# Another form for the tails' block of an MLP inside an attention and two-MLP kernel, with W1 splits, border transposes and spatial weights moved

### What is the reference?

```python
x = softmax(rotate(q) @ rotate(k).T / 8) @ v          # (4, 8, 576, 64) -> (4, 576, 512)
x = x + relu(norm(x) * g_ln @ w_ch1) @ w_ch2          # w_ch1 512x2048, w_ch2 2048x512
u, v = split(gelu_tanh(x @ w_in), 2)                  # w_in 512x1024
v_s = einsum('ts,bsd->btd', w_sg, norm(v) * g2) + b_sg[:, None]    # w_sg 576x576
out = x + (u * v_s) @ w_out                           # w_out 512x512
```

### Which lines change?

- The tails' block no longer uses seven products on sums. For each of the 16 hidden tiles there are two groups of three plain matmuls, 512 columns wide (eight products of the old size for a pair of hidden tiles), into two banks. ScalarE writes the high part of relu straight from PSUM, VectorE the low part; ScalarE copies a 512 wide row block of W2 and GpSimd subtracts for its low part. The buffers of lefts and rights are used in turns of three.
- The first products of the hidden layer of the tails alternate between two banks, and block 2's transposes go to four banks of their own.
- W1's tiles 2 and 3 are loaded and split (by GpSimd) in the last rounds of attention, not at the start of block 0.
- At the borders between the other blocks, the transposes stand further apart among the products, and the split of the last one moves into the next block.
- The spatial weights are copied from PSUM by ScalarE into a buffer in SBUF and split there by GpSimd, two instructions for each of the five column groups; TensorE waits for the copy alone before it goes on with the bank.

```diff
+        SQUARES = (0, 2, 3, 4)
+
+        def place(n):
+            return SQUARES.index(n)
+
+        def at_pair(n, g):
+
+            return place(n) * NG + g
+
+        def tail_left(f, x):
+            return lefts[:, f % 3, x, :]
+
+        def tail_right(f, x):
+            at = f % 3 * 2
+            return rights[:, at:at + 2].rearrange("p k x n -> p (k x n)")[:, DM * x:DM * (x + 1)]
+
+        def w2_rows(f):
+            return w2_raw[:, f, :] if f < 2 else w2_rest[:, f - 2, :]
+
+        def fc1_bank(n, f):
+            if is_tails(n) and f >= 2 and f % 2 == 0:
+                return seven_ps[0]
+            return fc1_ps
 
...
+                if is_round(r, PAIRS - 1):
+                    for f in range(2, 4):
+                        sp.wait_ge(w_lo, f - 1)
+                        load_weights(f)
...
+                if is_round(p, PAIRS):
+                    weight_sums(0, 0)
+                    wait_filled(pool, pair(PAIRS - 1), *[(f"G{t}", h) for t in range(NT) for h in range(2)], ("KT", 0))
+                    first_w1(2)
+                    first_w1(3)
...
+            def tail_w_low(f):
+                pool.wait_ge(tail_w_hi, f + 1)
+                nc.gpsimd.tensor_tensor(tail_right(f, 1), w2_rows(f), tail_right(f, 0).bitcast(f32), ALU.subtract).then_inc(tail_w_lo, 1)
+
+            def add_rest(n):
+                pool.wait_ge(y1_done, 4 * place(n) + 1)
                 add_to_y(n, 1, 1, 1, 6)
                 add_to_y(n, 1, 0, 0, 7)
                 add_to_y(n, 0, 1, 1, 8)
+
+            def rights_beside(n, g):
+                weight_sums(n, g)
+                for k in range(3):
+                    right_low(n, g, k)
+                if g == 0 and place(n) >= 2:
+                    add_to_y(n - 1, 1, 1, 0, 2)
+                right_low(n, g, 6)
+                if g == 0 and place(n) >= 2:
+                    add_rest(n - 1)
+
+            def tails_beside():
+                tail_w_low(0)
+                add_to_y(0, 1, 1, 0, 2)
+                tail_w_low(1)
+                add_rest(0)
+                for f in range(2, NF):
+                    tail_w_low(f)
+                    if f == 8:
+                        inverse_std(2)
+
+            for k in (0, 1, 2, 6):
+                right_low(0, 0, k)
+            for n in SQUARES:
+                for g in range(NG):
+                    if (n, g) != (0, 0):
+                        rights_beside(n, g)
+                    if g == 4 and not is_last(n):
+                        inverse_std(n + 1)
+                if n == 0:
+                    tails_beside()
+            add_to_y(NBLK - 1, 1, 1, 0, 2)
+            add_rest(NBLK - 1)
...
+            def spatial_split(c):
+                pool.wait_ge(wsT_raw, c + 1)
+                rows = P if c < NT else TAIL
+                raw = ws_flat[0:rows, c % 3, :]
+                nc.gpsimd.tensor_copy(wsT[0:rows, 0, c, :], raw).then_inc(wsT_hi, 1)
+                pool.wait_ge(wsT_hi, c + 1)
+                nc.gpsimd.tensor_tensor(wsT[0:rows, 1, c, :], raw, wsT[0:rows, 0, c, :].bitcast(f32), ALU.subtract).then_inc(wsT_lo, 1)
 
             for n in range(jobs_tv(B)):
...
+                for c in SPATIAL[n] if n < jobs_tv(1) else ():
+                    spatial_split(c)
...
+            def tail_high(f):
+                act.wait_ge(fc1, NF + f + 1)
+                if f < 3:
+                    act.wait_ge(fc2, SEVEN * (NG - 1) + f + 1)
+                else:
+                    act.wait_ge(tail_fc2, f - 2)
+                nc.scalar.activation(tail_left(f, 0), fc1_bank(1, f)[:, 0:2 * P], ACT.Relu).then_inc(tail_hid_hi, 1)
+
+            def tail_w_high(f):
+                if f < 3:
+                    act.wait_ge(fc2, SEVEN * (NG - 1) + 2 * f + 2)
+                else:
+                    act.wait_ge(tail_fc2, f - 2)
+                nc.scalar.activation(tail_right(f, 0), w2_rows(f), ACT.Copy).then_inc(tail_w_hi, 1)
+
+            def tails_high():
+                copy_fold(0, 0)
+                next_high(0, 3)
+                tail_high(0)
+                tail_w_high(0)
+                copy_fold(0, 1)
+                tail_high(1)
+                tail_w_high(1)
+                tail_w_high(2)
+                for f in range(2, NF):
+                    tail_high(f)
+                    if f + 1 < NF:
+                        tail_w_high(f + 1)
+                for c in range(DC):
+                    xT_high(2, c)
 
             def mlp1():
-                for n in range(NBLK):
+                for n in SQUARES:
                     for g in range(NG):
                         factors(n, g)
                         if is_last(n):
                             mlp2_weights_high(g)
-                for m in range(2):
-                    copy_fold(NBLK - 1, m)
+                    if n == 0:
+                        tails_high()
+                copy_fold(NBLK - 1, 0)
+                next_high(NBLK - 1, 3)
+                next_high(NBLK - 1, 4)
+                copy_fold(NBLK - 1, 1)
...
+            def tail_low(f):
+                dve.wait_ge(tail_hid_hi, f + 1)
+                nc.vector.scalar_tensor_tensor(out=tail_left(f, 1), in0=fc1_bank(1, f)[:, 0:2 * P], scalar=0.0,
+                                               in1=tail_left(f, 0).bitcast(f32), op0=ALU.max, op1=ALU.subtract).then_inc(tail_hid_lo, 1)
+
+            def fold_tails(t):
+                dve.wait_ge(tail_fc2, NF)
+                nc.vector.tensor_tensor(Yt[:, t, :], seven_ps[1 + t][:, :], Yt[:, t, :], ALU.add).then_inc(tail_folded, 1)
...
+            def tails_low():
+                fold(0, 0)
+                next_low(0, 3)
+                for step in range(1, 5):
+                    fold(0, step)
+                tail_low(0)
+                fold(0, 5)
+                fold(0, 6)
+                tail_low(1)
+                fold(0, 7)
+                for f in range(2, NF):
+                    tail_low(f)
+                    if 2 <= f < 2 + NT:
+                        tile_statistics(2, f - 2)
+                    if f == 2 + NT:
+                        mean_variance(2)
+                    if 9 <= f < 9 + NT:
+                        normalise(2, (f - 9,))
+                for c in range(DC):
+                    xT_low(2, c)
 
             def mlp1():
-                for n in range(NBLK):
+                for n in SQUARES:
                     for g in range(NG):
                         factors(n, g)
                         if is_last(n):
...
+            def spatial_tails():
+                dve.wait_ge(wsT_lo, NTT)
+                nc.vector.tensor_copy(wsT[TAIL:P, 0, NT, :], wsT[0:TAIL, 0, NT, :].bitcast(f32)).then_inc(wsT_hi, 1)
+                nc.vector.tensor_copy(wsT[TAIL:P, 1, NT, :], wsT[0:TAIL, 1, NT, :].bitcast(f32)).then_inc(wsT_lo, 1)
...
-                else:
-                    pe.wait_ge(hid_relu, n * NF + f)
+                elif is_tails(n) and f == 2:
+                    pe.wait_ge(folded, FREE_FOLDS[0])
+                elif is_tails(n) and f > 0:
+                    pe.wait_ge(tail_hid_lo, max(f - 1, 1))
+                elif n == 2 and f == 0:
+                    pe.wait_ge(tail_hid_lo, NF)
+                elif f > 0:
+                    pe.wait_ge(hid_relu, place(n) * NF + f)
...
-                if g == 0 and n > 0:
-                    pe.wait_ge(folded, FOLDS * (n - 1) + FREE_FOLDS[k])
+                if g == 0 and n == 2:
+                    if k == 0:
+                        pe.wait_ge(tail_hid_lo, NF - 1)
+                    elif k < 3:
+                        pe.wait_ge(tail_folded, k)
+                    else:
+                        pe.wait_ge(xT_lo, n * DC + k - 2)
+                elif g == 0 and n > 2:
+                    pe.wait_ge(folded, FOLDS * (place(n) - 1) + FREE_FOLDS[k])
                 elif g == 0 and k < 3:
...
-                    steps = [("fc1", 0), 0, ("fc1", 1), 1, ("x", 0), 2, 3, ("x", 1), 4, 5, ("x", 2), 6]
-                elif is_last(n) and g == NG - 1:
-                    steps = [0, ("x", 3), 1, 2, ("tails", 0), 3, 4, 5, 6]
+                    steps = [("fc1", 0), 0, ("fc1", 1), 1, ("x", 0), 2, 3, 4, ("x", 1), 5, 6, ("x", 2)]
+                elif g == NG - 1 and is_last(n):
+                    steps = [0, 1, ("x", 3), 2, 3, ("tails", 0), 4, 5, 6]
                 elif g == NG - 1:
-                    steps = [0, ("x", 3), 1, 2, ("fc1", 0), 3, 4, ("fc1", 1), 5, 6]
+                    steps = [0, 1, ("x", 3), 2, 3, ("fc1", 0), 4, 5, ("fc1", 1), 6]
...
+            def tail_product(f):
+                pe.wait_ge(tail_hid_lo, f + 1)
+                pe.wait_ge(tail_w_lo, f + 1)
+                for t in range(2):
+                    if f == 0:
+                        pe.wait_ge(folded, FREE_FOLDS[1 + t])
+                    for x, w in ((0, 0), (1, 0), (0, 1)):
+                        mm = nc.tensor.matmul(seven_ps[1 + t][:, :], tail_left(f, x)[:, P * t:P * (t + 1)], tail_right(f, w),
```

(63 more changed lines are left out.)

135 lines of the change are left out of this document (75 added, 60 removed).

### What does the profiler show before the change?

How to read it: one execution, slowest core, us unless ns; L and a number is a source line. 1 busy time by engine, 2 the same in 40 slices (tenths; PEclk the granted TensorE clock), 3 DMA queues, 4 the chain that set the end, 5 groups by cost and what they waited for, 6 DMA issues and landing times.

```text
span 983.4 us, 18631 instructions
## 1 busy us (share of the span) xinstructions
PE 928.7 (94%) x6225; PEld 857.4 (87%) x6225; DVE 755.3 (77%) x1231; ACT 566.4 (58%) x1253; POOL 570.0 (58%) x585
## 2 busy tenths in 40 slices
PE   4999999999998999977899999999999899999998
PEld 3999999999997799867699889988888798989897
DVE  4899899999997689888687779869997654563624
ACT  3999999999986455555454655555665231212111
POOL 4989899898842466688586667758884101010100
PEclk9999999999999899988799999999999999999999
DMA  6242332423322232000000000001120001001011
GB/s 169 73 104 73 89 96 67 105 74 87 76 82 73 60 106 70 20 1 1 1 2 1 1 1 2 1 1 44 65 67 1 1 1 43 1 21 34 1 44 54
DMA packets 44875, 44.48 MB, mean 45 GB/s; under 512 B 14016, under 2 KB 34752, under 8 KB 44672
## 3 DMA queue, kind: packets, MB, share of 16 engines
q1 hardware_dynamic: 44368, 43.21, 16.0%
q10 hardware_dynamic: 432, 0.30, 0.1%
HBM read 28.81 MB, written 4.72 MB: 34 GB/s over the span
## 4 chain that ended last, share of the span: by engine, by line
PE 79%; DVE 12%; ACT 3%; issue 2%; POOL 2%; DMA 1%; SPq 0%; ACTq 0%; DVEq 0%; POOLq 0%
PE fc_ps L1986 18%; PE seven_ps L2007 13%; PE ring_ps L1893 7%; PE scores_ps L1829 6%; PE wide_ps L2151 6%; PE wide_ps L2130 5%; PE ring_ps L1840 5%; PE bank_ps L2165 5%; PE bank_ps L2107 4%; DVE hid_sums L1517 3%; PE scores_ps L1822 2%; PE ring_ps L1776 2%; DVE lefts L1529 1%; DVE xT L1421 1%; ACT rights L1107 1%
## 5 line engine op out<-in xcount | busy, mean ns | idle before, releaser
L1986 PE MATMUL fc_ps<-xT,W1s 128*128 128x512 f32 (+1 forms) x960 | 221.5, 382 | 15.3 <-ACT hid L1066 14.6
L1986 PEld LDWEIGHTS fc_ps<-xT,W1s 128*128 128x128 f32 x960 | 170.3, 197 | 46.6 <-ACT hid L1066 13.9
L2007 PE MATMUL seven_ps<-rights,lefts 128*128 128x256 f32 x1512 | 204.2, 288 | 2.8 <-DVE lefts L1529 2.2
L2007 PEld LDWEIGHTS seven_ps<-rights,lefts 128*128 128x128 f32 x1512 | 196.6, 195 | 8.9 <-DVE lefts L1529 2.9
L898 POOL TENSOR_TENSOR rights<-w_rest,rights 128x256 fp32r<-128x256 f32 x105 | 97.7, 933 | 74.9 <-ACT rights L1107 74.9
L1343 DVE TENSOR_REDUCE nmax<-scores_ps 128x1 f32<-128x576 f32 x144 | 106.8, 752 | 17.4 <-PE scores_ps L1829 12.2
L929 POOL TENSOR_TENSOR rstd<-ve,power 128x1 f32<-128x1 f32 x18 | 14.7, 815 | 155.7 <-DVE ve L1684 155.7
L972 ACT ACTIVATE E<-scores_ps,nmax 128x576 f32<-128x576 f32 x128 | 95.7, 749 | 10.6 <-DVE nmax L1343 9.8
L1088 ACT ACTIVATE lefts<-hid_sums 128x256 fp32r<-128x256 f32 (+2 forms) x120 | 54.8, 457 | 78.8 <-DVE hid_sums L1517 71.1
L1352 DVE TENSOR_TENSOR prob_lo<-ring_ps,prob_hi 128x512 fp32r<-128x512 f32 x144 | 95.4, 682 | 2.2 <-ACT prob_hi L986 1.9
L1517 DVE TENSOR_TENSOR hid_sums<-hid 128x256 f32<-128x256 f32 (+1 forms) x80 | 56.6, 707 | 50.9 <-ACT hid L1066 50.4
(11 more groups left out here) (169 smaller groups left out, 2077.6 us busy)
## 6 DMA issues: line engine op xcount, KB each, us to landing
swapped_k<-stack SPq DMA_DIRECT2D x64, 144.0 KB, 2.5
w_raw<-in_w SPq DMA_DIRECT2D x18, 256.0 KB, 2.9
qk_raw<-in_k SPq DMA_DIRECT2D x16, 256.0 KB, 2.7
v_raw<-in_v SPq DMA_DIRECT2D x16, 256.0 KB, 2.7
qk_raw<-in_q SPq DMA_DIRECT2D x15, 256.0 KB, 2.8
w_rest<-in_w SPq DMA_DIRECT2D x7, 512.0 KB, 4.0
out<-out_sb SPq DMA_DIRECT2D x14, 256.0 KB, 2.4
w_raw<-in_win SPq DMA_DIRECT2D x4, 512.0 KB, 3.7
```

Of the source, the lines that this page charges most:

```text
L1986: mm = nc.tensor.matmul(fc1_ps[:, 0:cols], W1s[:, slot1(f), w, c, :], xT[:, x, c, 0:cols], start=first, stop=(c == DC - 1 and x == 1))
L2007: mm = nc.tensor.matmul(seven_ps[k][:, 2 * P * a:2 * P * (a + 1)], lefts[:, k, x, P * a:P * (a + 1)], rights[:, k, w, :], start=(g == 0 an ...
```

### What were the times without the change?

| | before |
|---|---|
| median of 3 runs | 981.69 us (980.41 to 982.06) |
| profiled execution, its own time | 985.15 us |
| its span | 983.4 us |
| TensorE matmul busy | 928.7 us (94%) |
| VectorE busy | 755.3 us (77%) |
| ScalarE busy | 566.4 us (58%) |
| GpSimd busy | 570.0 us (58%) |
| PE share of the chain that ended last | 79% |
| granted TensorE clock, mean | 0.983 of full |

### What was expected?

The prediction took TensorE to bound the kernel almost everywhere except the tails' stretch, which the change should make TensorE-bound too. Gains of 14 + 1 + 3 + 1.5 + 2 = 21.5 us gave 960.5 us, range 954 to 971.

### Faster or slower?

New time over old: 0.9613, so faster.

The changed kernel takes 943.39 us (median of 4 runs, 943.27 to 943.77); the kernel before takes 981.70 us on the same chip. The ratio is 0.9613, with a 95% interval of 0.9596 to 0.9629: 38.3 us faster, where 21.5 us were forecast.

The account below looks back on a forecast made before the run.

Parts of the forecast that it names:

- That TensorE would bound the new block: Tails' block: TensorE becomes the bound, 16 tiles need about 44 us of matmuls, 49 us with some 5 for both borders.
- The bound on GpSimd: Tails' block: GpSimd's 16 subtractions of double width take at most 26 us and, with the adds to Y, stay under 44.
- The length of the old block: Tails' block of the kernel before: said to fill about 63 of the 73 us from 405 to 478 us.
- The block's term of the sum: Tails' block: 14 us gained, from about 63 us for the old block to 49 us for the new one.
- The clock: After the tails' block: about 1 us more gained from TensorE's clock.
- The start of block 0: Start of block 0, TensorE busy 7.1 of 10 us at 0.89: W1 split earlier gives back about 2 us.
- Border transposes and spatial weights: Outside the tails' stretch: some 1.5 us from waits on border transposes, 3 us from the wait for the spatial split.
- The fear that GpSimd's queue would hold up the norms behind the spatial splits: Second MLP: spatial splits on GpSimd hold up its norms, part of the slower case of 986 us.
- The strongest way to a slower kernel: Tails' block: round trips not hidden, a tile over 4 us instead of 2.8, block 68 us, kernel 986 us; slower 0.02.
- The sum: Whole kernel: gains of 14 + 1 + 3 + 1.5 + 2 = 21.5 us, so about 960.5 us.

### Why was the prediction right in its direction and wrong in its size?

**The main cause.** The kernel is 38.3 us faster (981.7 to 943.4 us), and most of it comes from the new form of the tails' block. With the block and the border transposes alone the kernel took 952.1 us, 29.7 us less than before. In the traces the block went from 73.9 to 48.2 us. The old block was held up by VectorE, busy for 63.8 of the 73.9 us, and VectorE was slowed by GpSimd: with only GpSimd's sums and low parts in that block cut to one column, the same VectorE instructions took 42.5 us, the block 57.8 us and the kernel 967.3 us. (GpSimd's own busy time fell as well there, from 57.8 to 21.8 us; TensorE's waits had named it for only 0.4 us.) The new block has far fewer instructions on both engines (VectorE 18.2 us, GpSimd 29.4 us), and TensorE no longer waits. That GpSimd slows VectorE agrees with the Trainium skill, SBUF — State Buffer, "Who interferes with whom", by which a VectorE instruction with two SBUF inputs contends with a GpSimd instruction that reads SBUF, and one with a single SBUF input outside the two-port modes doesn't: here a subtraction of 128 columns with both inputs in SBUF fell from 790 to 292 ns when GpSimd had little to do, and an addition with one input in PSUM stayed at 682 ns. A subtraction of 128 columns in that same run took 0.29 us beside an idle GpSimd and 1.35 us beside its adds of 512 columns.

**That TensorE would bound the new block: right.** Its length was put at 44 us of matmuls by the rate of a steady stretch, 49 with its borders. It took 48.2 us, 47.8 of them busy, one hidden tile every 2.82 us. The bound on GpSimd held as well: an instruction of 512 columns took 1.29 us where twice 823 ns was allowed.

**The length of the old block: the step that failed.** It was put at 63 of the 73 us between 405 and 478 us, without a reason, as if 10 us of that window belonged to the neighbours. The timeline has its first hidden product at 407.2 us and block 2's first at 481.1 us: 73.9 us. The block's term of the sum, 63 - 49 = 14 us, measured 73.9 - 48.2 = 25.7 us. Of the 11.7 us between, 10.9 are the length of the old block and 0.8 that of the new one. (Some 0.7 us of the 25.7 are products of block 0 that the new order puts ahead of the tails' first.)

**The clock: named, and far too small.** It was given 1 us, for the stretch behind the block, and not worked out within it. But the row that was read had a clock of 0.88 from 405 to 478 us (0.87 over the block itself), and a lower clock is time in which TensorE counts as busy: its busy time there fell by 9.5 us (57.3 to 47.8 us) with more columns to pass, and 12 matmuls that take 1.60 us at full clock took 2.40 to 2.76 us shortly after each of the three longest waits for the relu. With the same matmuls as before and only GpSimd's instructions cut to one column, it fell by 7.4 us while the clock rose from 0.87 to 0.97. The 9.5 us are a part of the 25.7, and another 1.5 us lie in block 2 behind it, where the clock was 0.98. Over the whole kernel, a mean clock of 0.983 over 983 us against 1.00 is at most 16.7 us. A stall of TensorE is therefore dearer than its wait: one of 4.7 us put into the new block made it 7.1 us longer (55.3 against 48.2 us), because the pieces behind it ran at 2.93 and 2.53 us in place of 1.60 and 1.55. This agrees with the Trainium skill, TensorE: Matmul & The Clock Gate, "What's actually happening", by which the array's clock is gated by how busy TensorE has been recently.

**The start of block 0: right in kind, too small.** Splitting two tiles of W1 in attention was put at 2 us. Block 0 shortened by 7.5 us in the traces: TensorE's idle time from 7.4 us (96.2 - 88.8) to 2.4 us (88.7 - 86.3), and its clock from 0.96 to 1.00. With that edit alone on the kernel before, block 0 took 88.8 us and the kernel 977.5 us, 4.3 us less by the median. The step that failed was to look at one stretch of 10 us there, which held 2.9 us of idle time, and to take less than that; a second wait of 2.2 us and the slower matmuls behind both (a clock of 0.89, 0.94 and 0.83 in three stretches of 10 us from 310 us on) belonged to it as well.

**Border transposes and spatial weights: about right.** They were put at 1.5 and 3 us. TensorE's wait for the transposes fell from 9.3 to 2.7 us, of which 4.2 us stood in the old tails' block and are counted there; its wait for the spatial split fell from 3.6 to 0.8 us. The stretch that holds both shortened by 5.3 us (214.7 to 209.4); with the spatial weights and W1 split as before it took 212.3 us, so 2.4 us of it are the transposes' and 2.9 us the spatial weights'. The fear that GpSimd's queue would hold up the norms behind the spatial splits didn't come true: TensorE's idle time in the second MLP didn't grow.

**The strongest way to a slower kernel: didn't happen.** Each tile's round trip through ScalarE, VectorE and GpSimd was to show if a tile took over 4 us. It took 2.82 us, and with four additions put into VectorE's queue, which made its next split 3.5 us late, TensorE idled for only 0.25 us. Nor would a block of 68 us have made the kernel slower by itself: the old one took 73.9 us.

**A rival that was tested and fell.** The old block's longest waits (3.3 and 4.6 us) stood beside block 2's statistics and normalising on VectorE. Spread over six steps they left the kernel at 981.0 us (981.8 us before) and the block at 72.3 us, with VectorE still busy for 63.1 of them: where the lumps were put hardly changed what the block lost.

**The sum.** In the traces the spans differ by 41.9 us where 21.5 were forecast; the 20.4 us between are 12.2 in the tails' block with block 2 behind it (27.2 against 15), 5.5 at the start of block 0, 0.8 at the borders and the spatial weights, and 1.9 in attention and the rest of the second MLP, for which nothing was forecast. The medians differ by 38.3 us, 3.6 us less, because the traced execution of the kernel before took 985.2 us against its median of 981.7. (The forecast of 960.5 us is also 0.3 us off its own sum: 981.7 - 21.5 = 960.2.)

What stays open: GpSimd's instructions cut to one column gave back 16.1 of the 25.7 us of the block; the other 9.6 us come from the rest of the new form (fewer instructions on VectorE and ScalarE, a second bank for the hidden products, four banks for block 2's transposes, the products that moved to block 0), and these weren't parted. Nor was GpSimd's own shorter time parted from what it did to VectorE.

### What carries over to other kernels?

Cut a stage out by the timeline, from its first matmul to the next stage's first, before its length goes into a sum; a round window hid 11 us here. Count what a lower clock takes inside the busy time as well as the idle time: a stage that waits can pay twice. And a form with fewer multiplications can lose to the plain one in a small block, when its sums go to two engines and one of them slows the other: look at the mean time of the same instruction beside a busy and beside an idle neighbour.

### What did the runs show of the hardware that was not expected?

- The same VectorE subtraction of 128 columns with both inputs in SBUF took a mean of 790 ns beside GpSimd's instructions of 256 columns and 292 ns beside those of one column. Four such groups together lost 12.6 us in the block (32.3 to 19.7 us, adding up the groups shown), and all 107 instructions 21.3 us.
- Beside GpSimd's adds of 512 columns a subtraction of 128 columns took 1.35 us, against 0.29 us beside an idle GpSimd in the same run; an addition of 512 columns with one input in PSUM took 0.68 us both ways.
- The idle time of 4.7 us brought 2.3 us of slower matmuls behind it. An idle time of 0.25 us brought none.
- The mean granted clock of the kernel before differed between executions, 0.980 to 0.990 on one chip, with times of 979.3 to 985.8 us; that of the kernel after stayed at 1.00, with times within 0.5 us in four executions. The spread went with the stalls, though no run varied it alone.
